# The first tile's main conv: seven taps on VectorE and ScalarE in place of VectorE and TensorE

**Profile.** The page is one execution under the profiler, slowest core; times in us unless marked ns, Lnnn a source line. Parts: engine busy times, 40 slices in busy tenths (PEclk is TensorE's granted clock), DMA queues, the critical chain, the costliest instruction groups (busy, mean ns, idle before and its releaser), DMA issues.

```text
span 1068.6 us, 23850 instructions
## 1 busy us (share of the span) xinstructions
PE 1064.4 (100%) x9764; PEld 932.0 (87%) x9764; DVE 749.9 (70%) x1248; ACT 798.2 (75%) x1473; POOL 57.5 (5%) x86
## 2 busy tenths in 40 slices
PE   9999999999999999999999999999999999999998
PEld 8888888888888888888888888888888888888887
DVE  7588676686766857668576675866768676684576
ACT  7888677686776858768587685877868677686786
POOL 7571000000000000000000000000000000000000
PEclk9999999999999999999999999999999999999999
DMA  6430100201002020020200102011020110101001
GB/s 145 112 82 1 17 16 1 31 2 26 6 2 31 2 31 2 4 29 2 30 1 9 24 2 31 2 13 20 2 31 1 15 18 1 17 1 16 1 2 30
DMA packets 111101, 21.47 MB, mean 20 GB/s; under 512 B 102288, under 2 KB 110992, under 8 KB 110992
## 3 DMA queue, kind: packets, MB, share of 16 engines
q1 hardware_dynamic: 108432, 19.42, 10.8%
q10 hardware_dynamic: 2560, 0.52, 0.2%
HBM read 13.63 MB, written 6.29 MB: 19 GB/s over the span
## 4 chain that ended last, share of the span: by engine, by line
PE 100%; DVE 0%; ACT 0%; issue 0%; DVEq 0%
PE hidden L532 15%; PE hidden L526 10%; PE hidden L530 10%; PE hidden L528 10%; PE acc_main L600 10%; PE acc_main L598 10%; PE acc_main L596 10%; PE acc_edge L590 10%; PE acc_edge L587 10%; PE hidden L736 0%; PE hidden L544 0%; PE hidden L546 0%; PE hidden L750 0%; PE hidden L553 0%; PE hidden L548 0%; PE acc_edge L756 0%
## 5 line engine op out<-in xcount | busy, mean ns | idle before, releaser
L1109 DVE TENSOR_TENSOR g_lo<-g,g_hi 128x512 fp32r<-128x512 f32 x510 | 340.7, 700 | 238.9 <-ACT g_hi L819 234.2
L819 ACT CAST g_hi<-g 128x512 fp32r<-128x512 f32 x510 | 296.9, 618 | 226.5 <-PE acc_main L628 210.2
L532 PE MATMUL hidden<-op_edge,w_edge 64*128 64x512 f32 x768 | 247.9, 376 | 0.0
L1103 DVE SCALAR_TENSOR_TENSOR g<-hidden,pre 128x512 f32<-128x512 f32 x256 | 176.6, 690 | 65.9 <-ACT pre L807 58.8
L526 PE MATMUL hidden<-op_hi,w_main 64*128 64x512 f32 x512 | 192.8, 376 | 0.0
L544 PE MATMUL hidden<-op_hi,w_main 64*128 64x512 f32 x512 | 192.7, 376 | 0.0
L530 PE MATMUL hidden<-op_hi,w_main 64*128 64x512 f32 x512 | 192.5, 376 | 0.0
L528 PE MATMUL hidden<-op_lo,w_main 64*128 64x512 f32 x512 | 192.5, 376 | 0.0
L546 PE MATMUL hidden<-op_lo,w_main 64*128 64x512 f32 x512 | 192.5, 376 | 0.0
L548 PE MATMUL hidden<-op_hi,w_main 64*128 64x512 f32 x512 | 192.5, 376 | 0.0
L553 PE MATMUL hidden<-op_edge,w_edge 64*128 64x512 f32 x512 | 192.5, 376 | 0.0
(11 more groups left out here) (144 smaller groups left out, 2643.8 us busy)
## 6 DMA issues: line engine op xcount, KB each, us to landing
x_in<-in_x_dram SPq DMA_DIRECT2D x61, 64.0 KB, 2.4
out_dram<-y_main SPq DMA_DIRECT2D x120, 32.0 KB, 2.2
stage<-in_moe_w_out_dram SPq DMA_DIRECT2D x16, 192.0 KB, 2.8
stage<-in_moe_w_in_dram SPq DMA_DIRECT2D x32, 64.0 KB, 2.5
x_in_edge<-in_x_dram SPq DMA_DIRECT2D x62, 32.0 KB, 2.1
stage<-in_moe_w_in_dram SPq DMA_DIRECT2D x15, 128.0 KB, 2.3
out_dram<-y_edge SPq DMA_DIRECT2D x60, 32.0 KB, 2.2
x_in<-in_x_dram ACTq DMA_DIRECT2D x3, 64.0 KB, 2.9
```

Source lines behind the costliest of these rows:

```text
L532: done = nc.tensor.matmul(h[:], w_edge[l][top, i - 3, cols], in_turn(op_edge[l][b][top, :]), start=False, stop=False)
L819: nc.scalar.copy(hi_of(n, c)[:], g[c % SLOTS][:]).then_inc(g_hi_ready, 1)
L1109: nc.vector.tensor_tensor(lo_of(n, c)[:], g[c % SLOTS][:], hi_of(n, c)[:].bitcast(F32), ALU.subtract).then_inc(g_lo_ready, 1)
```

**Timings so far.**

| | before |
|---|---|
| time, median of 3 (lowest to highest) | 1070.35 us (1069.72 to 1070.77) |
| the profiled execution: its own time / its span | 1070.32 / 1068.6 us |
| PE busy | 1064.4 us (100%) |
| DVE busy | 749.9 us (70%) |
| ACT busy | 798.2 us (75%) |
| POOL busy | 57.5 us (5%) |
| granted TensorE clock | 1.0 of full |
| chain that ended last | PE 100% |

**Task.**

```python
# attn: x (2, 4096, 192), weight (8, 7): causal conv over 7 positions, softmaxed taps per head of 24 columns
w = softmax(weight); x_pad = 6 zero rows + x
x = sum over k of w[h, k] * x_pad[s + k]          # -> (8192, 192)
# moe (leaky): 192 -> 2048 -> 192
h = x @ w_in;  g = max(0.01 * h, h);  x = g @ w_out
# moe2 (smooth): 192 -> 2048 -> 192
h = x @ w_in2; g = h if h >= 1 else 0 if h <= -1 else (h + 1)**2 / 4
out = g @ w_out2
```

**Change tried.** The first tile's main conv is made for all 512 columns in `conv_main` (SBUF): the first tap on ScalarE, the other six on VectorE. TensorE's main conv and its diagonals go. The edge's diagonals move from GpSimd to ScalarE, three ahead of the first tap and four behind it. `keep_warm` runs nine matmuls of zeros in place of five ahead of the edge conv. ScalarE still rounds the last 128 columns (`last_hi`), now behind the rounding of the edge (`edge_hi`), and VectorE takes the low part of all 512 columns in one instruction.

```diff
-WARM_ON = 5
+WARM_ON = 9
+DIAGS_AHEAD = 3
-        first_main = acc_main[0][:, first_part]
-        last_main = hidden[3][:, 0:T - SPLIT]
+        first_main = conv_main[:]
 # gpsimd
-            pool.wait_ge(same_step, 3)
-            pool.wait_ge(taps_ready, 1)
-            for i in range(TAPS):
-                nc.gpsimd.tensor_scalar(edge_diag[i], same, taps[:, 1, i:i + 1], None, ALU.mult
-                                        ).then_inc(edge_diag_ready, 1)
 # tensor
             keep_warm(WARM_ON)
-            pe.wait_ge(x_turned, 1)
-            for i in range(TAPS):
-                pe.wait_ge(main_diag_ready, i + 1)
-                last = nc.tensor.matmul(last_main, main_diag[i], x_main[0][:, SPLIT + i:T + i],
-                                        start=i == 0, stop=i == TAPS - 1)
-            last.then_inc(last_convolved, 1)
             pe.wait_ge(half_moved, 1)
             for i in range(TAPS):
                 pe.wait_ge(edge_diag_ready, i + 1)
 # scalar
             def last_hi():
 
-                act.wait_ge(last_convolved, 1)
-                nc.scalar.copy(op_hi[LEAKY][EVEN][:, last_part], last_main).then_inc(first_rounded, 1)
+                act.wait_ge(first_tapped, TAPS)
+                nc.scalar.copy(op_hi[LEAKY][EVEN][:, last_part], conv_main[:, last_part]).then_inc(first_rounded, 1)
...
             for i in range(TAPS):
-                nc.scalar.activation(main_diag[i], same, ACT.Copy, scale=taps[:, 0, i:i + 1]).then_inc(main_diag_ready, 1)
-            move_half((0, EVEN, 0))
+                if i == DIAGS_AHEAD:
+                    act.wait_ge(x_turned, 1)
+                    nc.scalar.activation(first_main, x_main[EVEN][:, 0:T], ACT.Copy, scale=taps[:, 0, 0:1]
+                                         ).then_inc(first_tapped, 1)
+                    move_half((0, EVEN, 0))
+                nc.scalar.activation(edge_diag[i], same, ACT.Copy, scale=taps[:, 1, i:i + 1]).then_inc(edge_diag_ready, 1)
...
             round_w_in(0)
-            last_hi()
             round_w_in(1)
             round_w_out(0)
             edge_hi((0, EVEN, 0))
+            last_hi()
             edge_low((0, EVEN, 0))
             edge_top((0, EVEN, 0))
 # vector
             def first_tap(i):
 
-                src, w = x_main[EVEN][:, i:i + SPLIT], taps[:, 0, i:i + 1]
-                if i == 0:
-                    dve.wait_ge(x_turned, 1)
-                    nc.vector.tensor_scalar(first_main, src, w, None, ALU.mult).then_inc(first_tapped, 1)
-                else:
-                    dve.wait_ge(first_tapped, i)
-                    nc.vector.scalar_tensor_tensor(out=first_main, in0=src, scalar=w, in1=first_main,
-                                                   op0=ALU.mult, op1=ALU.add).then_inc(first_tapped, 1)
+                src, w = x_main[EVEN][:, i:i + T], taps[:, 0, i:i + 1]
+                dve.wait_ge(first_tapped, i)
+                nc.vector.scalar_tensor_tensor(out=first_main, in0=src, scalar=w, in1=first_main,
+                                               op0=ALU.mult, op1=ALU.add).then_inc(first_tapped, 1)
...
             def first_lo():
 
                 dve.wait_ge(main_rounded, 1)
-                nc.vector.tensor_tensor(op_lo[LEAKY][EVEN][:, first_part], first_main,
-                                        op_hi[LEAKY][EVEN][:, first_part].bitcast(F32), ALU.subtract)
-            def last_lo():
-
                 dve.wait_ge(first_rounded, 1)
-                nc.vector.tensor_tensor(op_lo[LEAKY][EVEN][:, last_part], last_main,
-                                        op_hi[LEAKY][EVEN][:, last_part].bitcast(F32), ALU.subtract
-                                        ).then_inc(first_main_ready, 1)
+                nc.vector.tensor_tensor(op_lo[LEAKY][EVEN][:], first_main, op_hi[LEAKY][EVEN][:].bitcast(F32),
+                                        ALU.subtract).then_inc(first_main_ready, 1)
...
             dve.wait_ge(taps_ready, 1)
-            first_tap(0)
             turn_x_edge(first)
             for i in range(1, TAPS):
                 first_tap(i)
             first_hi()
             first_lo()
-            last_lo()
             edge_lo(first)
```

More of the change, by code:

```diff
@@ L171, in bass_conv_mlp_mlp @@
         edge_diag_ready = sem("edge_diag_ready")
-        main_diag_ready = sem("main_diag_ready")
-        last_convolved = sem("last_convolved")
         first_rounded = sem("first_rounded")
@@ L270, in bass_conv_mlp_mlp @@
         edge_diag = [g[1 + i // 4][:, (i % 4) * P:(i % 4 + 1) * P] for i in range(TAPS)]
-        main_diag = [pre[i // 4][:, (i % 4) * P:(i % 4 + 1) * P] for i in range(TAPS)]
         first_part, last_part = slice(0, SPLIT), slice(SPLIT, T)
-        first_main = acc_main[0][:, first_part]
-        last_main = hidden[3][:, 0:T - SPLIT]
+        first_main = conv_main[:]
         logits_wide = hidden[1][:, 0:2 * P].rearrange("p (a b) -> p a b", b=P)
@@ L1033, in first_tap @@
             def first_tap(i):
-                src, w = x_main[EVEN][:, i:i + SPLIT], taps[:, 0, i:i + 1]
-                if i == 0:
-                    dve.wait_ge(x_turned, 1)
-                    nc.vector.tensor_scalar(first_main, src, w, None, ALU.mult).then_inc(first_tapped, 1)
-                else:
-                    dve.wait_ge(first_tapped, i)
-                    nc.vector.scalar_tensor_tensor(out=first_main, in0=src, scalar=w, in1=first_main,
-                                                   op0=ALU.mult, op1=ALU.add).then_inc(first_tapped, 1)
+                src, w = x_main[EVEN][:, i:i + T], taps[:, 0, i:i + 1]
+                dve.wait_ge(first_tapped, i)
+                nc.vector.scalar_tensor_tensor(out=first_main, in0=src, scalar=w, in1=first_main,
+                                               op0=ALU.mult, op1=ALU.add).then_inc(first_tapped, 1)
             def first_hi():
                 dve.wait_ge(first_tapped, TAPS)
-                nc.vector.tensor_copy(op_hi[LEAKY][EVEN][:, first_part], first_main).then_inc(main_rounded, 1)
+                nc.vector.tensor_copy(op_hi[LEAKY][EVEN][:, first_part], conv_main[:, first_part]).then_inc(main_rounded, 1)
             def first_lo():
                 dve.wait_ge(main_rounded, 1)
-                nc.vector.tensor_tensor(op_lo[LEAKY][EVEN][:, first_part], first_main,
-                                        op_hi[LEAKY][EVEN][:, first_part].bitcast(F32), ALU.subtract)
-            def last_lo():
                 dve.wait_ge(first_rounded, 1)
-                nc.vector.tensor_tensor(op_lo[LEAKY][EVEN][:, last_part], last_main,
-                                        op_hi[LEAKY][EVEN][:, last_part].bitcast(F32), ALU.subtract
-                                        ).then_inc(first_main_ready, 1)
+                nc.vector.tensor_tensor(op_lo[LEAKY][EVEN][:], first_main, op_hi[LEAKY][EVEN][:].bitcast(F32),
+                                        ALU.subtract).then_inc(first_main_ready, 1)
             def edge_hi(tile):
```

**Effect.** The kernel needs nearly the same time, 0.27% more.

The changed kernel takes 1073.36 us in the median (1071.78 to 1075.27), against 1070.32 us before: a ratio of 1.0027, 95% interval 1.0018 to 1.0036. It is slower, by about 3.0 us. Eight of its ten executions lie at 1073.35 us or above and show a mean granted clock of 0.997 or 0.998; the other two, at 1071.78 and 1071.82 us, show 1.0. The profiled execution (1073.36 us, span 1071.6 us) is one of the eight.

The account below looks back on a forecast made before the run. TensorE was taken to bound the kernel, so only the first job's opening counted: near 12.15 us against 12.11 us, a sum of +0.05 us, give or take 0.4 us. Forecast 1070.3 us, between 1069.5 and 1071.1 us; same 0.91.

Parts of the forecast that it names:

- Six taps of 0.76 us on VectorE: First tile's main conv: VectorE starts near 6.6 us; six taps, about 0.03 us between them, end near 11.3 us.
- The rounding, no longer than a tap of 0.76 us: VectorE's cast of 384 columns behind the six taps, no longer than a tap, is done before 12.1 us.
- The low part, an instruction like a tap,: VectorE's low part, ahead of the job's fifth matmul: follows at about 12.85 us, when that matmul wants it.
- The job opens near 12.15 us: TensorE's first job opens when the main conv is rounded: first matmul near 12.15 us, against 12.11 us before.
- The strongest way to the other side, a lower clock when the job opens: TensorE, idle about 11.0 to 12.1 us, runs the job's first ten microseconds at half speed: about 1075 us; slower 0.06 overall.
- 18 passes of zeros (nine matmuls of two passes) to stand in for the main conv's time, and the edge conv behind them, ending at about 11.0 us: TensorE ahead of the job: warm-up of 18 passes lasts 4.37 us, edge conv runs from about 7.85 to 11.0 us.

**Why the prediction was wrong.**

It forecast 1070.3 us and no difference; measured were 1073.36 us, 3.04 us more than before. The main cause is where the change puts the running sum of the first tile's conv: in SBUF, where VectorE's taps and GpSimd's subtractions for the weights hold each other up. TensorE's list of jobs opens 1.16 us late (13.27 against 12.11 us), which with a wait behind it makes about 1.4 us. The other 1.55 us is the clock: TensorE, left with a pause of 2.2 us ahead of the opening, is granted 1.2 GHz in place of 2.4 for 3.4 us in the profiled execution. With the sum put back into PSUM and the pause filled with matmuls of zeros, the rest of the change left in, the kernel took 1070.57 us, ratio to before 1.0004 (0.9996 to 1.0013).

- **Six taps of 0.76 us on VectorE, the step that failed first.** Three took 0.76 us and three 1.11 us, which is 1.05 us more. The 0.761 us was a mean over 84 taps of the later tiles, of which 78 came after 127 us, when GpSimd had ended its work; none of those took over 0.754 us. In the trace of the kernel before, the row of that line which gives the spread (duration min/median/max in ns) shows a longest tap of 1107 ns, and two rows of the timeline show the same meeting there, in the second job:

```profile
L1003 DVE SCALAR_TENSOR_TENSOR conv_main<-x_main,taps,conv_main x84: 699/750/1107, 66.4 to 923.4; 128x512 f32<-128x512 f32 x84
L1003 DVE SCALAR_TENSOR_TENSOR acc_main<-x_main,taps,acc_main x5: 744/754/756, 15.4 to 23.6; 128x512 f32<-128x512 f32 x5
```

```profile
66.36 2.25 DVE L1003 SCALAR_TENSOR_TENSOR conv_main<-x_main,taps,conv_main 128x512 f32<-128x512 f32 x2
...
66.88 1.18 POOL L447 TENSOR_TENSOR w_edge<-stage,w_edge 128x256 fp32r<-128x256 f32 x1
```

  With the sum in `acc_main` (PSUM) no tap was over 0.756 us, though GpSimd worked then too; with it in `conv_main` (SBUF) the longest took 1.107 us, and two taps beside GpSimd's 1.18 us took 2.25 us. The change moves the first tile's taps from the one kind to the other, and there GpSimd is at work. The one tap that reads the sum from PSUM and writes it to SBUF took 0.75 us beside a subtraction of 0.73 us, in every profile, so for a tap it is the sum read from SBUF that meets GpSimd.
- **The rounding, no longer than a tap of 0.76 us.** This term held: the rounding of 384 columns took 0.77 us beside GpSimd, though 0.36 us without its subtractions. **The low part, an instruction like a tap,** did not: for 512 columns it took 1.10 us beside GpSimd and 0.69 us without. It came so late that the fifth matmul waited for it: that matmul stands with 0.48 us in the chain, where 0.22 us is the rule.
- **The job opens near 12.15 us.** It opened at 13.27 us. With GpSimd's six subtractions left out it opened at 12.13 us, with the sum in PSUM at 12.21 us: the sum up to the opening was right but for the three taps that meet GpSimd, 1.05 of the 1.12 us between forecast and measured. The late opening and the wait for the low part come to 1.16 + 0.26 = 1.42 us; the changed kernel with the pause filled took 1071.81 us (ratio 1.0016, 1.0007 to 1.0025), the two unslowed executions of the changed kernel 1071.8 us.
- **The strongest way to the other side, a lower clock when the job opens.** It was named, and it happened in eight of ten executions, in the profiled one at 1.2 GHz from about 15.15 to 18.55 us; of its size, ten microseconds at half speed and 1075 us, a third came, 3.4 us and 1.55 us of the median. Giving it a few chances in a hundred was the second failure. Even where the job opened at 12.1 to 12.2 us and the pause was only 1.1 to 1.2 us, as forecast (both read from profiled executions without a fall), the clock fell in 7 of 11 executions, twice over: without GpSimd's subtractions and with the sum in PSUM. A forecast with every tap sized rightly would still have been too low for most executions, 1071.7 to 1072.3 us.
- **18 passes of zeros (nine matmuls of two passes) to stand in for the main conv's time, and the edge conv behind them, ending at about 11.0 us.** The edge conv ended at 11.05 us, in part by luck. The zeros ended at 7.63 us, where the forecast had 7.85; the edge conv took 3.63 us in its row, where the kernel before has 3.19 us, because its first two passes followed at 0.43 us and the others at about 0.22 us. The forecast's own sum, 7.85 us and 3.03 us, makes 10.9 us and not 11.0. The plan itself missed its aim: the main conv had filled TensorE's time up to the opening, and the zeros were put ahead of the edge conv, not into the pause behind it.

The Trainium skill, page "SBUF — State Buffer", section "Who interferes with whom", says that a VectorE instruction with two inputs in SBUF contends with a GpSimd instruction that reads SBUF, and that one with at most one such input does not, outside of the modes in which VectorE uses two ports. The taps here agree on both sides: 1.11 us with the sum in SBUF and 0.77 us with it in PSUM, beside the same subtractions. The Trainium skill, the same page, section "Summary: rules for kernel authors", says that of two such instructions the second one to issue is blocked until the first has finished. The trace differs: a tap and a subtraction that meet come in turns of 1.13 us, where 0.76 and 0.73 us one behind the other would make 1.49 us, so a part of each still overlaps.

What decides in which execution a pause of 1.1 us brings the lower clock was not found, and stays open.

**What to carry to other kernels.**

Before a VectorE chain is moved from PSUM to SBUF, look at what GpSimd does in that stretch (here 1.11 us a tap beside its subtractions, 0.76 us without them), and read the spread of the instruction's row, not its mean: a mean taken where GpSimd rests is no price for a place where it works. When work is taken off TensorE ahead of a dense stretch, ask how long TensorE then pauses; here a pause of 1.1 us cost 1.3 to 1.7 us in 14 of 22 executions (the medians with a fall against those without), and zeros put into the pause itself, enough of them at the 0.12 to 0.13 us that a pass took there, removed that. Two small causes in one opening, a late operand and a pause, are separated by filling the pause: what is left is the late operand.

**What the runs showed of the hardware.**

- VectorE and GpSimd, each reading two large tensors from SBUF: a 512-column multiply-add 1.11 us in place of 0.76, a 256-column subtraction 1.17 in place of 0.73. A VectorE cast with a single input in SBUF is held up as well: 0.77 us in place of 0.36.
- With the sum in PSUM the multiply-add takes the same time as in SBUF without GpSimd, 0.77 against 0.76 us. A multiply-add that reads the sum from PSUM and writes it to SBUF isn't slowed either: 0.75 us beside a subtraction of 0.73 us.
- Pauses are known from the profiled executions alone. The granted clock fell to 1.2 GHz in 14 of 16 executions of the two kernels whose profile shows a pause of 2.2 us, and in 14 of 22 of the two whose profile shows 1.1 to 1.2 us; with zeros up to the opening, or with 0.82 us left in the profiled execution, in none of 22. In the two profiles with a fall it came not in the pause but in the dense work behind it, 1.9 us behind the opening for 3.4 us in the one and 0.2 us behind it for 6.8 us in the other.
- The same 18 passes of zeros took 4.21 us at the start of the kernel and 2.17 us behind the edge conv, twice the speed. The granted clock in the profile reads 1.0 in both stretches, so at the start of this kernel it is the spacing of the passes, and not that column, which shows the lower level.
